# Moving sixteen ScalarE copies per half-batch from the mixing stage to the start of the linear stage

### What does this kernel compute?

```python
# B=4, H=8, S=768, D=48
for t in range(S):
    cur = einsum('bhd,bhe->bhde', u * k[t], v[t])
    y[t] = einsum('bhd,bhde->bhe', r[t], state + cur)
    state = w[t] * state + einsum('bhd,bhe->bhde', k[t], v[t])
# x = y as (B, 768, 384)
# layer 2: for each of 4 experts: q, k, v = x @ wq, wk, wv;
#          causal softmax(q k^T / 8) @ v @ wo, weighted by a top-2 gate
# layer 3: xk, xr = lerp of x and its previous token
#          out = sigmoid(xr @ w_r) * (relu(xk @ w_k)**2 @ w_v)
```

### What was edited?

On ScalarE the two calls of `diagonal` leave the mixing stage. The first chunk's diagonal is now written at the start of the linear stage, ahead of the eviction of the first chunk's transposed keys, and the second chunk's right behind that eviction. The third chunk's stays where it was. The other engines' programs are the same, and so are all waits.

```diff
             def linear_step(h, s):
                 n = HC * h + s
-                if s == 2:
+                if s == 0 or s == 2:
                     diagonal(n)
                 if s < HC:
                     keys_by_token(n)
+                if s == 0:
+                    diagonal(n + 1)
                 if s >= 1:
                     x_chunk(n - 1)
...
                 for t in range(KT):
                     scaled(h, 0, t)
-                if has(h + 2):
-                    diagonal(HC * (h + 2))
-                    diagonal(HC * (h + 2) + 1)
                 sigmoids(h)
                 gate_exponentials(h + 1)
```

### Where does the old version spend its time?

One profiled execution on the slowest core, in us unless ns is written; L12 is line 12 of the kernel. 1 busy time (PEld: TensorE's weight loads), 2 busy tenths in 40 slices (PEclk: granted clock), 3 DMA queues, 4 the chain that ended last, 5 costly groups with the idle time before them and its releaser, 6 DMA issues.

```text
span 701.6 us, 12410 instructions
## 1 busy us (share of the span) xinstructions
PE 683.9 (97%) x4864; PEld 448.6 (64%) x4864; DVE 385.7 (55%) x753; ACT 320.9 (46%) x805; POOL 153.7 (22%) x199
## 2 busy tenths in 40 slices
PE   7969999999999999999999999999999999999998
PEld 7856666666656665666656665666665666566554
DVE  7897986382854656537463738637476223551200
ACT  2454566522662266622655227662175314563340
POOL 7772530053201601017010522004320000000000
PEclk9998999999999999999999999999999999999999
DMA  9996500004400080000800044000000000000000
GB/s 230 298 348 182 171 14 1 1 1 127 140 1 1 24 242 2 1 1 24 242 2 1 1 119 147 2 1 1 35 1 2 1 23 12 1 1 12 23 0 35
DMA packets 36922, 43.37 MB, mean 62 GB/s; under 512 B 2560, under 2 KB 27264, under 8 KB 36608
## 3 DMA queue, kind: packets, MB, share of 16 engines
q1 hardware_dynamic: 36864, 42.57, 20.8%
HBM read 37.84 MB, written 4.72 MB: 61 GB/s over the span
## 4 chain that ended last, share of the span: by engine, by line
PE 93%; DVE 3%; ACT 1%; POOL 1%; issue 1%; DVEq 0%; POOLq 0%; ACTq 0%
PE bank L924 81%; PE bank L928 6%; PE bank L1087 3%; PE bank L1083 3%; DVE idec L652 1%; DVE att L713 0%; ACT k_sb L442 0%; ACT shared L460 0%; DVE nmax L680 0%; DVE shared L693 0%; POOL rk_sb L345 0%; ACT shared L451 0%; DVE dec L644 0%; DVE cmp L761 0%; POOL rk_sb L343 0%
## 5 line engine op out<-in xcount | busy, mean ns | idle before, releaser
L924 PE MATMUL bank<-wv_sb,k_sb 128*128 128x384 f32 x384 | 139.4, 497 | 0.0
L924 PE MATMUL bank<-xk_sb,wk_sb 128*128 128x384 f32 x384 | 138.1, 499 | 0.0
L924 PEld LDWEIGHTS bank<-xk_sb,wk_sb 128*128 128x128 f32 x384 | 68.4, 190 | 42.9 <-issue 5.5
L924 PEld LDWEIGHTS bank<-wv_sb,k_sb 128*128 128x128 f32 x384 | 67.5, 190 | 38.8 <-issue 3.7
L652 DVE RECIPROCAL idec<-dec 112x260 f32<-112x260 f32 x48 | 82.8, 1755 | 0.5
L451 ACT ACTIVATE shared<-bank,nmax 128x128 f32<-128x128 f32 (+5 forms) x96 | 59.9, 629 | 47.3 <-DVE nmax L680 47.3
L680 DVE TENSOR_REDUCE nmax<-bank 128x1 f32<-128x128 f32 (+5 forms) x96 | 55.4, 619 | 46.7 <-PE bank L924 46.7
L376 POOL TENSOR_TENSOR state<-state,carry 112x512 f32<-112x512 f32 x20 | 22.0, 1099 | 260.1 <-DVE state L732 133.4
L924 PE MATMUL bank<-xT_sb,wqk_sb 128*128 128x384 f32 (+1 forms) x240 | 64.1, 424 | 0.6 <-ACT xT_sb L498 0.6
L481 ACT ACTIVATE att<-ident,bonus 128x128 f32<-128x128 f32 x192 | 58.0, 391 | 13.7 <-DVE bonus L660 10.7
L673 DVE TENSOR_TENSOR out_sb<-bank,sg_sb 128x384 f32<-128x384 f32 x24 | 13.4, 557 | 85.2 <-PE bank L924 84.9
(11 more groups left out here) (91 smaller groups left out, 922.2 us busy)
## 6 DMA issues: line engine op xcount, KB each, us to landing
rk_sb<-in_rk SPq DMA_DIRECT2D x24, 384.0 KB, 7.1
v_sb<-in_v SPq DMA_DIRECT2D x24, 256.0 KB, 7.5
w_sb<-in_wT SPq DMA_DIRECT2D x24, 227.5 KB, 4.8
r_sb<-in_rT SPq DMA_DIRECT2D x24, 224.0 KB, 5.1
k_sb<-in_kT SPq DMA_DIRECT2D x24, 224.0 KB, 6.3
out<-out_sb SPq DMA_DIRECT2D x24, 192.0 KB, 1.9
wk_sb<-in_w_k SPq DMA_DIRECT2D x1, 1536.0 KB, 12.3
wv_sb<-in_w_v SPq DMA_DIRECT2D x1, 1536.0 KB, 16.1
```

The costliest lines, as they stand in the source:

```text
L924: return nc.tensor.matmul(out, lhsT, rhs, start=start, stop=stop)
```

### How fast was the old version?

| what | value |
|---|---|
| median time | 703.36 us (703.33 to 703.38) |
| time of the profiled execution | 703.36 us |
| its span | 701.6 us |
| TensorE busy | 683.9 us, 97% |
| VectorE busy | 385.7 us, 55% |
| ScalarE busy | 320.9 us, 46% |
| GpSimd busy | 153.7 us, 22% |
| diagonal copies on ScalarE | 192, 391 ns each |
| granted TensorE clock | 0.995 |

### What was predicted before the run?

TensorE, busy for 97% of the span, was taken to bound the kernel. A 1.2 us stop in each of six half-batches gave 7.2 us, with late weights 7.5 us: 710.8 us, range 708.0 to 713.0.

### What happened to the run time?

The edit cost 0.8% of the run time.

The changed kernel took 708.89 us (median of four runs, 708.0 to 709.71) against 703.35 us before (703.18 to 703.38). The ratio is 1.008, with a 95% interval of 1.0067 to 1.0091: slower by 5.5 us. The profiled execution took 708.54 us with a span of 706.8 us.

The account below looks back on a forecast made before the run.

Parts of the forecast that it names:

- The cause: Start of the linear stage: eight copies ahead of the transposed keys' eviction make TensorE wait at the state update, 7.2 us in all.
- No gain at the old place: Mixing stage, ahead of the sigmoids: taking away 4.77 us of ScalarE copies gives nothing back, since ScalarE was ahead there.
- The way by which the kernel might have come out faster: Gate product's sigmoids gain about 0.2 us a half while TensorE's queue absorbs the late eviction: 702.5 us; no separate chance given.
- No cost from the second diagonal and the late masks: Linear stage: first chunk's mask at 308.1 to 309.4, second eight copies done by 311.0, before the 312.76 eviction; no more cost.
- the stop of TensorE: At the state update: it starts at about 308.65 instead of 307.44 us, 1.2 us in each of six half-batches.
- the allowance for late weights: TensorE after each stop: weights not loaded ahead add a little, taking the loss from 7.2 to 7.5 us.
- The delay: Key eviction behind the eight copies: starts near 308.05 and ends near 308.58 us, where it ran from 306.65 to 307.18.
- the slack: Between the key eviction's end at 307.18 and TensorE's state update at 307.44 us: about 0.25 us.

### Why was the prediction right, and which term was too large?

**The cause, as forecast.** The loss is that ScalarE, which runs its program in order, writes eight diagonal copies before it evicts the transposed keys, and TensorE comes to the state update before the keys are there. With both diagonals kept in the linear stage but put behind that eviction, the kernel took 703.89 us against 703.2 us for the kernel before in the same comparison (ratio of the means 1.0004, interval 0.9993 to 1.0015), where the changed kernel takes 708.89 us. In the trace of the changed kernel the key eviction starts 1.32 to 1.36 us later in its stage than before and all work behind the update 0.88 to 0.94 us later, once in each of six stages: 5.44 us. The medians are 5.54 us apart, and the 0.10 us between lies well inside the spread of the runs (708.0 to 709.71 us).

**No gain at the old place, as forecast.** The forecast was that the sixteen copies taken from ScalarE ahead of the sigmoids give nothing, since the sigmoid waits for TensorE there. After the change the idle time before the first sigmoid is 5.94 us, which was 1.27 us before: the copies' 4.77 us became idle time, to within 0.1 us. The row that showed it beforehand was the idle time behind the copies and its releaser, not the busy time of ScalarE. The way by which the kernel might have come out faster, 0.2 us a stage from an earlier ScalarE, did not happen: with the copies moved but behind the key eviction no stage was shorter at all. (The sum of that way was off, too: six times 0.2 us below 703.36 us is 702.2 us, not 702.5 us.)

**No cost from the second diagonal and the late masks, as forecast.** The second eight copies end at 312.41 us in the third stage, ahead of the next key eviction at 315.23 us, which waits for TensorE. VectorE's masks waited 39.6 us for the diagonals in the changed kernel, the most striking new number on its page. It is harmless: with both diagonals behind the key eviction, so even later, the masks waited up to 8.36 us a stage instead of up to 6.95 us and the loss was gone. An engine that is not the bottleneck may wait.

**The term that was mis-sized: the stop of TensorE, 1.2 us a stage (1.25 us with the allowance for late weights) where the loss was 0.91 us on average.** The sum was the eviction's delay less the slack that TensorE had. The delay was foreseen well, 1.40 us against 1.36 us. What was too small was the slack, 0.2 us where it is 0.42 us. Rows of the kernel before, third stage, that show it:

```profile
306.45 1.47 PE L924 MATMUL bank<-wv_sb,k_sb 128*128 128x384 f32 x4
...
307.76 1.04 PE L924 MATMUL bank<-v_sb,ktok 128*112 128x128 f32 x8
...
308.63 2.10 PE L924 MATMUL bank<-wv_sb,k_sb 128*128 128x384 f32 x6
```

The prediction read when TensorE took up the update from its weight load, at 307.44 us, and the eviction had ended at 307.18 us. But that load ran ahead, while the mix products before it were still on (to 307.92 us): the first matmul of the update came at 307.76 us, 0.32 us behind its weights. In the changed kernel the order is load at 310.13 us, matmul at 310.17 us, only 0.04 us apart. So a late load can give up its lead before TensorE loses anything. From the matmul the slack comes out right: 307.76 less 307.18 is 0.58 us between eviction and matmul; 0.10 us of it (310.07 to 310.17 us in the changed kernel) stays as the least distance, and 0.06 us goes because the eight matmuls, whose weights are then not loaded ahead, take 1.10 us, not 1.04 us. That leaves 0.42 us. The allowance for those weights, 0.3 us over six stages, was about right: six times 0.06 us is 0.36 us.

Seen from TensorE, the 0.94 us of this stage are 0.71 us of stop, 0.16 us by which the update's first matmul had started ahead of the end of the mix product in front of it (307.76 against 307.92 us), and 0.06 us of slower matmuls, to within 0.01 us. The idle time on the page alone would have given too little.

The Trainium skill has this in "TensorE: Matmul & The Clock Gate", section "Architectural detail": TensorE's queue can pull weight loads ahead of matmuls still in flight, while ScalarE and VectorE are strictly first in, first out. Both halves agree with this trace: the lead of 0.32 us that shrinks to 0.04 us, and the eviction that stands behind copies nobody needs yet.

**The slack is a threshold, and the runs show it.** With four of the eight copies ahead of the eviction it came 0.19 us later and the kernel took 703.20 us, no different from before. With six, 0.78 us later, each stage lost 0.31 to 0.37 us and the kernel took 705.05 us. With eight, the change itself, it is 0.88 to 0.94 us. With all sixteen it was 3.26 us in the third stage. With six, eight and sixteen the eviction's delay less TensorE's is 0.42 or 0.43 us in the third stage. With this slack instead of 0.2 us, which has the slower matmuls in it, the prediction's own 1.40 us would have left 0.98 us a stage, 5.9 us in all, and the time 709.2 us, against 708.89 us measured.

### What carries over to other kernels?

Where one engine is busy for 97% of the span, moving work between the others matters only at the places where it waits for them: ask at the new place what stands behind the moved work in the same engine's program, and when the bottleneck needs it. Put work that nobody needs soon behind the eviction that somebody does. Measure the slack to the start of the consumer's matmul, not to its weight load, and take the moved work's full stride less that slack.

### What did the runs show of the hardware that was not expected?

A stop of TensorE of about 3 us may cost more than itself. With all sixteen copies ahead of the key eviction TensorE stood still six times, for 3.00 or 3.04 us. After four of the stops its granted clock was 0.50 (half of 2.4 GHz, 1.2 GHz) for some 3 us. It fell 0.9 to 1.4 us after the work had resumed in the first, fourth and sixth stage, but in the fifth at once: the clock is 0.51 already in the first half microsecond (495.65 to 496.15 us). Those four stages lost 1.64 to 1.71 us more than the other two: 6.7 us over the kernel. The rows of the first stage (stretch and its length, busy time by engine, then the granted clock third from the end):

```profile
142.00:143.00 1.00, 0.00 (x0) 0.00 (x0) 0.00 (x0) 1.00 (x4) 0.00 (x0) 1.00 0.00 0
143.00:144.00 1.00, 0.85 (x8) 0.88 (x9) 0.00 (x0) 0.05 (x1) 0.00 (x0) 1.00 0.00 0
144.00:145.00 1.00, 1.00 (x5) 0.70 (x4) 0.67 (x2) 0.00 (x0) 0.00 (x0) 0.54 0.00 0
145.00:146.00 1.00, 1.00 (x3) 0.39 (x3) 0.18 (x1) 0.00 (x0) 0.74 (x1) 0.50 0.00 0
146.00:148.00 2.00, 2.00 (x8) 0.87 (x8) 0.00 (x0) 0.00 (x0) 1.92 (x3) 0.62 0.00 0
148.00:150.00 2.00, 2.00 (x29) 1.75 (x27) 0.61 (x2) 0.09 (x1) 0.34 (x1) 1.00 0.00 0
```

Full clock less the granted clock, summed over the three rows from 144.00 to 148.00 us, is 1.72 us of lost time (0.46, 0.50 and twice 0.38), an estimate that agrees with the 1.71 us that this stage lost beyond the third, where the clock stayed at 1.00. Stops of the same length left the clock at 1.00 in the second and third stage, and the 0.7 us stops of the changed kernel left it at 1.00 throughout, from 60 to 700 us, as it was in the kernel before. Which stops are hit was not tried: this is one run of one kernel.

The Trainium skill, "TensorE: Matmul & The Clock Gate", section "What's actually happening", says that the clock has these two levels, that idle time takes it to the lower one, and that the moment depends on a counter that runs free of the kernel. The two levels agree with these rows (1.00 and 0.50). Idle time came before the lower one in four of the six stops and left the clock as it was after the other two; the third point fits that, equal stops with unequal outcome, and no run here shows the counter.
